# Who empties the narrowed tokens, when GpSimd may start a group's second weights, and the order of a group's first two sets

### What does this kernel compute?

```python
q_bits = (einsum('bhsd,dk->bhsk', q, proj) > 0); k_bits = ...   # B=2, H=8, S=768, D=64, 6 bits
mask = q_bucket[:, :, :, None] == k_bucket[:, :, None, :]
attn = softmax(where(mask, q @ k.T / sqrt(D), -1e9))
x = (attn @ v) as [1536, 512]
x = (sigmoid(x @ w_gate) * (x @ w_val)) @ w_out        # d_ff 1536
h = x @ w_in                                           # d_ff 2048
g = where(h >= 1, h, where(h <= -1, 0, (h + 1) ** 2 / 4))
out = g @ w_out2                                       # [1536, 512], float32
```

### Which lines change?

Six things are moved; the arithmetic is the same.

1. `empty_y`: ScalarE copies all of the narrowed tokens out of PSUM, VectorE none; one semaphore `emptied_y` stands for `y_act` and `y_dve`.
2. In a group's first set ScalarE rounds the next set's weights (`round_w(n + 1)`) after its first evacuation and before `empty_y`; before, this stood at the end of the set before.
3. GpSimd's sums for a group's second set wait until all of the group's `x_low` are made; before, they waited for `hl_ready` of the last tiles of the set two before.
4. In a hinge group's first set ScalarE evacuates the next set's first product between the relu and the square, and VectorE evacuates that set's product 1 before it adds the hinge parts; in the second set VectorE's evacuations 2 and 3 stand before one tile operation each.
5. The units of a hinge group's second set lie at products 4, 5 and 6 (2, 2, 4) and no longer from product 2 on.
6. In value sets that are neither a group's second nor its last, VectorE evacuates product 6 before it multiplies the second gate tile; in a hinge group's last set the order of `rest_x`, `sum_x` and `add_hinge` differs.

```diff
@@ -334,7 +334,7 @@
         zeroed = sem("zeroed")
         clamped, hinge_parts, hinge_done = sem("clamped"), sem("hinge_parts"), sem("hinge_done")
         hh_ready, hl_ready, tile_used = sem("hh_ready"), sem("hl_ready"), sem("tile_used")
-        y_act, y_dve = sem("y_act"), sem("y_dve")
+        emptied_y = sem("emptied_y")
         bank_ready = sem("bank_ready")
         o_act, o_dve, stored = sem("o_act"), sem("o_dve"), sem("stored")
 
@@ -447,8 +447,8 @@
                     load_wo(wo2_v, f)
                 if n == FIRSTS[3] + 3:
 
-                    for half, ready in ((0, y_act), (HT, y_dve)):
-                        sp.wait_ge(ready, 3)
+                    sp.wait_ge(emptied_y, 3)
+                    for half in (0, HT):
                         sp.dma_start(out_v[0, :, half:half + HT, :], osb[:, half:half + HT, :]).then_inc(stored, 16)
             for r in range(T):
 
@@ -641,7 +641,7 @@
             for n in range(2, NSETS):
                 if n - 1 in FIRSTS[1:]:
 
-                    pool.wait_ge(hl_ready, 2 * pair_of(n - 2) + 2)
+                    pool.wait_ge(x_low, R * (group_of(n) + 1))
                 sums_a(n)
                 sums_b(n)
                 low_a(n)
@@ -758,8 +758,7 @@
                     pe.wait_ge(wo_split, T1 // 2 + (t - TILES1) // 2 + 1)
                 g = t // T1 if t < TILES1 else 2 + (t - TILES1) // T2
                 if g and t in (T1, TILES1, TILES1 + T2):
-                    pe.wait_ge(y_act, g)
-                    pe.wait_ge(y_dve, g)
+                    pe.wait_ge(emptied_y, g)
 
             def down1(t, c):
 
@@ -819,7 +818,7 @@
                 if ends:
                     return (2, 2, 1, 1, 1, 1, 20)[r]
                 if n in (N1 + 1, FIRSTS[3] + 1):
-                    return (0, 0, 1, 1, 2, 2, 2)[r]
+                    return (0, 0, 0, 0, 2, 2, 4)[r]
                 return (2, 2, 1, 1, 2, 2, 2)[r]
 
             pe.wait_ge(ident_ready, 1)
@@ -936,8 +935,7 @@
                     if r in (1, 3, 4, 5):
                         act.wait_ge(x_sums, 4 * (g - 1) + {3: 1, 1: 2, 4: 3, 5: 4}[r])
                     elif g > 1:
-                        act.wait_ge(y_act, g - 1)
-                        act.wait_ge(y_dve, g - 1)
+                        act.wait_ge(emptied_y, g - 1)
                 elif r == 1:
                     act.wait_ge(x0_sums, 4)
                 act.copy(high_x(r), raw_x(g, r)).then_inc(x_high, 1)
@@ -993,27 +991,33 @@
                     act.wait_ge(*emptied(n, 6 - second))
                     act.activation(hidden(pp, second), hidden(pp, second), ACT.Sigmoid).then_inc(sig_done, 1)
 
+            def hinge_relu(t):
+                act.wait_ge(clamped, t - TILES1 + 1)
+                act.activation(tile(t), tile(t), ACT.Relu, bias=minus_one).then_inc(hinge_parts, 1)
+
+            def hinge_square(t):
+                act.activation(tmp[:, :], tmp[:, :], ACT.Square, bias=half, scale=0.5).then_inc(hinge_parts, 1)
+
             def hinge_part(t):
-                m = t - TILES1
-                act.wait_ge(clamped, m + 1)
-                act.activation(tile(t), tile(t), ACT.Relu, bias=minus_one).then_inc(hinge_parts, 1)
-                act.activation(tmp[:, :], tmp[:, :], ACT.Square, bias=half, scale=0.5).then_inc(hinge_parts, 1)
+                hinge_relu(t)
+                hinge_square(t)
 
             def empty_y(g):
 
                 if g < 2:
                     act.wait_ge(tile_used, T1 * (g + 1))
-                    act.copy(x[:, g, 0:2, 0:512], ps[:, 0:2, :])
-                    act.copy(x[:, g, 0:2, 512:S], ps[:, 4, :].rearrange("p (c n) -> p c n", c=2)).then_inc(y_act, 1)
+                    act.copy(x[:, g, :, 0:512], ps[:, 0:KT, :])
+                    act.copy(x[:, g, :, 512:S], ps[:, 4:6, :].rearrange("p a (c n) -> p (a c) n", c=2)).then_inc(emptied_y, 1)
                 else:
                     act.wait_ge(tile_used, TILES1 + T2)
                     act.wait_ge(x_low, 4 * R)
-                    act.copy(osb[:, 0:HT, :], ps[:, 0:HT, :]).then_inc(y_act, 1)
+                    act.copy(osb, ps[:, 0:T, :]).then_inc(emptied_y, 1)
 
             def gate_set(n):
                 pp, g = pair_of(n), group_of(n)
                 first_product(n)
                 if n in FIRSTS:
+                    round_w(n + 1)
                     empty_y(g - 1)
                 else:
                     round_tile(2 * pp - 2)
@@ -1044,15 +1048,19 @@
                     round_x(g, 5)
                     if n >= WO2:
                         round_wo2(n)
-                    round_w(n + 2)
 
             def hinge_set(n):
                 t, g = 2 * pair_of(n), group_of(n)
                 ahead = n + 1 in FIRSTS
-                first_product(n)
+                if n - 1 not in FIRSTS:
+                    first_product(n)
                 if n in FIRSTS:
+                    round_w(n + 1)
                     empty_y(g - 1)
-                    hinge_part(t)
+
+                    hinge_relu(t)
+                    first_product(n + 1)
+                    hinge_square(t)
                     return
                 round_tile(t - 2)
                 hinge_part(t - 1)
@@ -1228,8 +1235,7 @@
                 if k == 0:
                     dve.wait_ge(x_low, R * g)
                     if g > 1:
-                        dve.wait_ge(y_act, g - 1)
-                        dve.wait_ge(y_dve, g - 1)
+                        dve.wait_ge(emptied_y, g - 1)
                     dve.tensor_tensor(xt[:, 0], b22, b12, ALU.subtract).then_inc(x_sums, 1)
                 if k == 1:
                     dve.wait_ge(x_sums, done + 1)
@@ -1310,17 +1316,6 @@
                 dve.wait_ge(hinge_parts, 2 * (t - TILES1 + 1))
                 dve.tensor_tensor(tile(t), tile(t), tmp[:, :], ALU.add).then_inc(hinge_done, 1)
 
-            def empty_y(g):
-                if g < 2:
-                    dve.wait_ge(tile_used, T1 * (g + 1))
-                    dve.tensor_copy(x[:, g, 2:4, 0:512], ps[:, 2:4, :])
-                    dve.tensor_copy(x[:, g, 2:4, 512:S],
-                                    ps[:, 5, :].rearrange("p (c n) -> p c n", c=2)).then_inc(y_dve, 1)
-                else:
-                    dve.wait_ge(tile_used, TILES1 + T2)
-                    dve.wait_ge(x_low, 4 * R)
-                    dve.tensor_copy(osb[:, HT:T, :], ps[:, HT:T, :]).then_inc(y_dve, 1)
-
             def sum_ahead(n):
 
                 g = group_of(n)
@@ -1340,8 +1335,6 @@
                 sum_ahead(n)
                 empty(n, 5)
                 empty(n, 6)
-                if n in FIRSTS:
-                    empty_y(g - 1)
 
             def value_set(n):
                 t, g = 2 * pair_of(n), group_of(n) + 1
@@ -1352,8 +1345,13 @@
                 empty(n, 4)
                 sum_ahead(n)
                 empty(n, 5)
-                gate_second(n)
-                empty(n, 6)
+                if n - 1 in FIRSTS or n + 1 in FIRSTS:
+
+                    gate_second(n)
+                    empty(n, 6)
+                else:
+                    empty(n, 6)
+                    gate_second(n)
                 gate_first(n)
                 if n + 1 in FIRSTS:
                     rest_tile(t)
@@ -1367,36 +1365,44 @@
             def hinge_set(n):
                 t, g = 2 * pair_of(n), group_of(n)
                 ahead = n + 1 in FIRSTS
-                empty(n, 1)
-                if n not in FIRSTS:
+                if n - 1 not in FIRSTS:
+                    empty(n, 1)
+                if n - 1 in FIRSTS:
+
+                    empty(n, 2)
                     rest_tile(t - 2)
+                    empty(n, 3)
                     add_hinge(t - 1)
-                empty(n, 2)
-                empty(n, 3)
-                if n not in FIRSTS:
-                    rest_tile(t - 1)
+                else:
+                    if n not in FIRSTS:
+                        rest_tile(t - 2)
+                        add_hinge(t - 1)
+                    empty(n, 2)
+                    empty(n, 3)
+                    if n not in FIRSTS:
+                        rest_tile(t - 1)
                 if ahead:
                     rest_x(g + 1, 0)
                 empty(n, 4)
-                if ahead:
-                    rest_x(g + 1, 1)
+                if n - 1 in FIRSTS:
+                    rest_tile(t - 1)
                 sum_ahead(n)
                 empty(n, 5)
                 clamp(t)
                 if ahead:
-                    sum_x(g + 1, 3)
+                    rest_x(g + 1, 1)
                 empty(n, 6)
                 if n in FIRSTS:
-                    empty_y(g - 1)
+                    empty(n + 1, 1)
                 add_hinge(t)
                 clamp(t + 1)
                 if ahead:
                     rest_tile(t)
+                    sum_x(g + 1, 3)
+                    add_hinge(t + 1)
                     rest_x(g + 1, 2)
-                    add_hinge(t + 1)
-                    rest_x(g + 1, 3)
```

(2 more changed lines are left out.)

### What did one profiled run look like?

How to read it: one execution, slowest core, us unless ns; L and a number is a source line. 1 busy time by engine, 2 the same in 40 slices (tenths; PEclk the granted TensorE clock), 3 DMA queues, 4 the chain that set the end, 5 groups by cost and what they waited for, 6 DMA issues and landing times.

```text
span 799.0 us, 12190 instructions
## 1 busy us (share of the span) xinstructions
PE 778.3 (97%) x4403; PEld 718.2 (90%) x4403; DVE 564.7 (71%) x867; ACT 457.1 (57%) x731; POOL 551.4 (69%) x533
## 2 busy tenths in 40 slices
PE   7999999999999999999999999999999999999998
PEld 6899999998979999999899999988999988899996
DVE  5888888887888576446975655597678677666554
ACT  4888988988997424335434334454455464534543
POOL 4667767778889998877885887776657756466420
PEclk9999999999999999999999999999999999999999
DMA  7896586475100212202021221111121111101002
GB/s 146 183 191 138 134 174 139 82 153 119 54 1 27 77 58 79 77 29 79 27 80 54 80 80 53 53 54 54 37 71 53 47 32 69 65 26 53 1 1 79
DMA packets 61930, 60.08 MB, mean 75 GB/s; under 512 B 28384, under 2 KB 51632, under 8 KB 61872
## 3 DMA queue, kind: packets, MB, share of 16 engines
q1 hardware_dynamic: 61712, 59.32, 28.8%
q10 hardware_dynamic: 160, 0.00, 0.0%
HBM read 37.75 MB, written 3.15 MB: 51 GB/s over the span
## 4 chain that ended last, share of the span: by engine, by line
PE 77%; DVE 8%; ACT 6%; issue 5%; POOL 3%; DMA 0%; SPq 0%; POOLq 0%; DVEq 0%; ACTq 0%
PE ps L748 11%; PE ps L749 11%; PE ps L750 11%; PE ps L778 8%; PE ps L789 5%; PE ps L791 5%; PE ps L790 5%; PE ps L779 4%; PE ps L714 4%; ACT ph L907 2%; PE ps L731 2%; PE ps L732 2%; PE ps L702 2%; DVE probs L1200 2%; PE ps L705 2%
## 5 line engine op out<-in xcount | busy, mean ns | idle before, releaser
L748 PE MATMUL ps<-xop,wset 128*128 128x384 f32 x560 | 191.2, 341 | 5.0 <-DVE u L1276 3.9
L749 PE MATMUL ps<-xop,wset 128*128 128x384 f32 x560 | 189.5, 338 | 0.0
L750 PE MATMUL ps<-xop,wset 128*128 128x384 f32 x560 | 189.0, 338 | 0.0
L1276 DVE TENSOR_TENSOR u<-ps,u 128x384 f32<-128x384 f32 x144 | 79.5, 552 | 102.0 <-PE ps L750 101.8
L516 POOL TENSOR_TENSOR wset<-stage,wset 128x512 fp32r<-128x512 f32 x39 | 54.3, 1392 | 122.0 <-ACT wset L955 122.0
L748 PEld LDWEIGHTS ps<-xop,wset 128*128 128x128 f32 x560 | 105.4, 188 | 20.2 <-issue 8.2
L1211 DVE TENSOR_TENSOR pl<-ps,ph 128x768 fp32r<-128x768 f32 x96 | 91.4, 954 | 26.5 <-ACT ph L907 25.4
L749 PEld LDWEIGHTS ps<-xop,wset 128*128 128x128 f32 x560 | 105.5, 188 | 3.8
L491 POOL TENSOR_SCALAR probs<-probs,small 128x768 f32<-128x768 f32 x96 | 88.3, 927 | 24.9 <-DVE small L1205 22.1
L750 PEld LDWEIGHTS ps<-xop,wset 128*128 128x128 f32 x560 | 105.4, 188 | 0.0
L522 POOL TENSOR_TENSOR wset<-wsum,wset 128x1024 fp32r<-128x1024 f32 x39 | 97.1, 2489 | 0.0
(11 more groups left out here) (137 smaller groups left out, 1721.7 us busy)
## 6 DMA issues: line engine op xcount, KB each, us to landing
stage<-in_moe_w_in_dram SPq DMA_DIRECT2D x16, 512.0 KB, 3.4
stage<-in_moe_w_out_dram SPq DMA_DIRECT2D x14, 512.0 KB, 4.0
stage<-in_moe_w_gate_dram SPq DMA_DIRECT2D x12, 512.0 KB, 4.3
stage<-in_moe_w_val_dram SPq DMA_DIRECT2D x12, 512.0 KB, 3.6
ops<-qh SPq DMA_DIRECT2D x15, 384.0 KB, 5.3
ops<-kh SPq DMA_DIRECT2D x28, 192.0 KB, 5.1
qn<-in_q_dram SPq DMA_DIRECT2D x16, 192.0 KB, 4.5
kn<-in_k_dram SPq DMA_DIRECT2D x16, 192.0 KB, 5.0
```

Of the source, the lines that this page charges most:

```text
L748: pe.matmul(dst, high[:, c, :], high_x(r)[:, c, :], start=(c == 0), stop=False)
L749: pe.matmul(dst, high[:, c, :], low_x(r)[:, c, :], start=False, stop=False)
L750: last = pe.matmul(dst, low[:, c, :], high_x(r)[:, c, :], start=False, stop=(c == 1))
L1276: dve.tensor_tensor(dst, bank(n, r), other, ALU.add).then_inc(e_dve, 1)
```

### How fast was the old version?

| | |
|---|---|
| time, median of 3 (lowest, highest) | 798.59 us (798.53, 802.11) |
| profiled execution, its own time | 800.75 us |
| its span | 799.0 us |
| TensorE matmul busy | 778.3 us (97%) |
| VectorE busy | 564.7 us (71%) |
| ScalarE busy | 457.1 us (57%) |
| GpSimd busy | 551.4 us (69%) |
| chain that ended last, by engine | PE 77%, DVE 8%, ACT 6%, issue 5%, POOL 3% |

### What did the forecast say?

TensorE was taken to bound the kernel, so only its losses can be won: 1.1 + 1.1 + 0.9 + 0.4 + 0.1 = 3.6 us. Predicted 795.0 us, range 792.4 to 799.2.

### Faster or slower?

Run time went down by 0.91%.

The changed kernel takes 792.41 us (median of 4, 792.20 to 792.82) against 799.86 us (median of 4, 798.53 to 802.11) for the kernel before: ratio 0.9909, 95% interval 0.9889 to 0.9930. Run again beside the experiments on one chip it took 792.22 against 798.70 us, ratio 0.9912 (0.9899 to 0.9925), 6.5 us less. The first comparison has the larger gain, 7.4 us, because two of its four executions of the kernel before took over 801 us.

What follows compares the result with a forecast made beforehand.

Steps and rivals of the forecast that it cites:

- TensorE is the bound, and only what it loses can be won: Whole kernel: TensorE runs almost without a gap outside the starts of groups; together 6.0 us can be had.
- Small waits elsewhere, the hinge set that prepares group 3 among them, may give 0.1 us: Outside sets 12, 25 and 33: small TensorE waits, also in the hinge set preparing group 3, may give 0.1 us.
- 1.1 us in each of the two second sets of the hinge groups, and 0.9 us of the clock: Sets 25 and 33: 1.1 us won in each as the hl wait goes, plus half of the clock's 1.8 us.
- about 1 us of new idle: Sets 25 and 33: the fifth product waits for VectorE, with hinge sum and clamp ahead of evacuation 2, about 1 us each.
- VectorE's copies stand ahead of the hinge sum, and moving them to ScalarE is part of what helps: Set 24: narrowed-token copies, the first 1.21 us, delay the hinge sum; TensorE then waits 1.56 us for hl; ScalarE takes them.
- the other two moves that the prediction named without pricing them apart: Hinge groups: first product taken between relu and square, and units needing hl put two products later; no separate size given.
- GpSimd held back until the rests of x are done wins 0.4 us at the first group: Set 12: with GpSimd's sums held until the rest_x pair is done, 0.4 us of wait goes.
- The pair of rests that took 3.46 us before: Set 12: the last rest_x pair took 3.46 us, claimed to run beside GpSimd's sums.
- The strongest way to slower, weights late for the second sets: Weights late by 2 us at each of three groups while hinge sets win nothing: 804.6 us; chance of slower 0.07.
- the 393 us that the prediction had: GpSimd's sums for set 13, begun at 386.80 before, would begin at about 393, after x_low.
- half a term on the winning side: Stretch around set 24, mean clock 0.89: half of the clock's 1.8 us counted as won, 0.9 us in the sum.

### Why was the prediction right in direction and 2.6 us short?

The kernel before took 798.7 us and the changed one 792.2 us on one chip. The main cause is that VectorE's evacuations, which TensorE's product after next waits for, no longer stand behind long operations on tiles. It acts in two places of about equal weight: in the value sets of the gated layer, where putting back the old order alone costs 3.0 us (795.24 us), and at the hinge groups' starts and ends, where the rest lies. The prediction had the second place and not the first.

- **TensorE is the bound, and only what it loses can be won: right.** The two traces differ in five places and agree within 0.1 us everywhere else, and nothing at the end took the gain back. Waits and the clock account for 6.7 of the 8.3 us between them; where in the busy stretches the rest lies is open.

- **Small waits elsewhere, the hinge set that prepares group 3 among them, may give 0.1 us: the term that was mis-sized.** It gave 4.1 us. The value sets' order (evacuation of product 6 ahead of the second gate product) gave 3.0 us: the eight gate sets behind those value sets are shorter by 0.2 to 0.6 us each. In the kernel before the gate product takes 1.3 us beside GpSimd's sums, and the next set's second product waits up to 0.6 us for the evacuation behind it. The list of TensorE's waits over the whole span has 3.9 us in 13 waits for an evacuated `u`; the part from 330 us on, without sets 0 to 6, has 2.3 us in 9, and I had priced these at next to nothing. The hinge set that prepares the next group (set 31) gave another 1.1 us (793.35 us with the old order there), because an operand's rest that took 2.2 us stood ahead of evacuation 5. Put alone into the kernel before, the value sets' order saves the same 2.9 us in the gated layer, but only 1.0 us by medians (797.86 against 798.89 us): 7 of 12 executions then had a lowered clock, and the waits at the hinge groups' starts were still there.

- **1.1 us in each of the two second sets of the hinge groups, and 0.9 us of the clock: size near, part by luck.** The traces give 2.3 and 1.5 us, 3.8 in all against 3.1. But 1.7 us of that (14.98 us with matmuls in the first of the two sets, against 13.28) are the clock, which in the kernel before had fallen in the traced execution and in only 3 of 11 others; without the fall the two sets win 0.6 and 1.5 us, 2.1 in all where the sum had 2.2. The wait for `hl` went and a wait for evacuation 2 came, 0.91 us in one and about 0.6 us in the other set, as forecast ("about 1 us of new idle").

- **VectorE's copies stand ahead of the hinge sum, and moving them to ScalarE is part of what helps: of little weight.** With half of the copies put back on VectorE the kernel took 792.56 us, 0.3 us more; in the trace the first hinge group's second set is 0.8 us longer. What carries those sets is a pair, the other two moves that the prediction named without pricing them apart: evacuations first, and the units that need `hl` two products later. Each half put back alone costs as much as the whole change gives: 798.84 us with the units early, 798.93 us with the evacuations late, 797.32 us with both old. By the fastest execution of each half, at full clock, 4.0 and 4.8 us of that are waits; the rest is mostly the clock that falls behind them. With the evacuations first, `hl` is made later, and units left at product 2 wait 2.87 us for it; with the units late but the evacuations behind the sum and the clamp, TensorE has no units to run while it waits for evacuations, 3.6 us of waits.

- **GpSimd held back until the rests of x are done wins 0.4 us at the first group: right in size, the cause only half right.** Set 12, the group's first, did win 0.4 us, but with GpSimd's old wait put back alone nothing was lost (791.91 us): its sums then stretch the rests to 1.49 us without harm. Only with ScalarE's rounding also back at its old place did the set take 8.17 us again in place of 7.7. The pair of rests that took 3.46 us before ran mostly beside GpSimd's low parts (2.00 and 1.45 us, from 392.39 us on) and not beside its sums, as the prediction has it, and the low parts wait for that rounding. Whether GpSimd's wait would do it with the rounding early was not run. I had not seen that together the two also push GpSimd's work into the next clamp (1.55 us in place of 0.56), which costs 0.9 us later, so that both are worth nothing measurable: 792.48 us without them.

- **The strongest way to slower, weights late for the second sets: did not happen.** GpSimd began at 390.9 us, 0.5 us before set 12, which by the old start of that set is the 393 us that the prediction had; it was done with the second set's weights at 398.4 us, 0.7 us before that set, and no wait of TensorE for them stands in the trace. Where time was lost in the experiments beyond the waits themselves, it was the clock behind gaps of 1.5 to 3 us, which the forecast had as half a term on the winning side.

### What carries over to other kernels?

Before pricing a reordering, list the waits of the bounding engine over the whole span and by how often they come: waits of up to 0.6 us that return in every second set were worth 3.0 us here, more than the two conspicuous gaps (2.1 us without the clock). On an engine that evacuates for a bounding engine, put the evacuation first and the long operation on tiles behind it, and then move the bounding engine's consumer of that tile later by as much: the two moves belong together, and each alone left this kernel 6 to 7 us slower than both. A part of a change that moves shared work out of one collision should be followed to where that work lands.

### What did the runs show of the hardware?

- **The tensor clock fell behind gaps of 1.5 us and more, and not every time.** In the kernel before, with 0.85 us of matmuls in the 2 us from 549 to 551 us, the granted clock was 0.80 there and 0.50 (1.2 GHz) in the next 2 us. Over the traces of all kernels, at the second sets of the hinge groups, the clock fell in or right behind each of the four waits of 1.91, 2.27, 2.46 and 2.87 us. Where the longest wait was 1.47 to 1.65 us it fell in three of seven sets: behind 1.56 us in the kernel before but not behind its 1.54 us in set 33, nor behind 1.65 us with both old. With the evacuations late, set 25 held 3.45 us of idle time in four waits, the longest 1.48 us, and the clock stayed at 1.00. One fall cost 1.5 to 1.9 us (a set's time less its idle time, against the same set at full clock). The traces with a mean clock of 0.998 hold one fall, those with 0.996 two and the one with 0.994 three, so the mean clock of an execution tells how often it fell. In the set where it fell in the kernel before, 1.8 us without a matmul thus cost about twice their own length, and one trace does not tell whether another execution pays that.

- **VectorE's operations between SBUF operands stretched beside GpSimd, its evacuations did not.** The clamp (a tensor_scalar on 128x768) took 0.56 us in the kernel before at 548.20 us, with GpSimd idle, and 1.55 us in the changed kernel beside GpSimd's `wo` pair; a rest of x took 0.95 us alone and up to 2.20 us; the evacuations, whose one input is in PSUM, took 0.54 to 0.56 us with GpSimd busy or idle. The Trainium skill, SBUF — State Buffer, section "Who interferes with whom", states that a VectorE instruction with two SBUF inputs contends with a GpSimd instruction that reads SBUF, that one in a 2-port mode contends too, and that whichever issues first holds the shared ports for its whole instruction while the other blocks. The traces here agree in which operations stretch, and in one case in the order too: where the clamp started 0.04 us ahead of GpSimd's sum, the clamp took its 0.56 us and the sum 1.13 us in place of 0.73.
